# Attention, expert layer and MLP on one core: copies, clears and loads of the first two heads in other places

### Which function is being tuned?

```python
# q, k, v: (4, 8, 576, 64)
scores = scale * np.matmul(q, k.transpose(0, 1, 3, 2))
scores = np.where(block_i >= block_j, scores, -1e9)      # blocks of 64
attn = np.exp(scores - scores.max(-1, keepdims=True))
attn = attn / (attn.sum(-1, keepdims=True) + 1e-09)
x = np.matmul(attn, v)                                   # -> (2304, 512)
logits = x @ w_gate + np.log1p(np.exp(x @ w_noise)) * noise
# top 2 of 8 experts: out += weight * (relu(x @ w1[e]) @ w2[e])
h = out @ w_in
return (h * np.clip(h + 3.0, 0.0, 6.0) / 6.0) @ w_out
```

### What was edited?

The copies of the high parts of heads 0 and 1 go from VectorE to ScalarE, interleaved with its own conversions. Most clears of pads go from VectorE to GpSimd, ahead of the mask rows there; the clears of `v_aug` stay on VectorE, one half behind each of the first two heads' maxima. GpSimd's first mask select waits for one of the two fills in place of both. The gate product of the first pair is issued a turn later, between the maxima of head 1, and the maxima of head 1 don't wait for it any more. The second pair of q and k is loaded ahead of the transposed v, and the loads of v of the second pair and of the first four weight units are issued behind the copies of head 3 and head 4.

```diff
 # DMA queue (SP)
             load_qk(0)
             sp.dma_start(gate_raw[:], w_gates).then_inc(gate_loaded, 16)
+            load_qk(1)
             load_vt(0)
-            load_qk(1)
-            load_v(0)
             sp.wait_ge(rows_made, 2)
             ...
+            load_v(0)
             load_vt(1)
-            load_v(1)
-            sp.wait_ge(rows_sent, 32 * (RING - EARLY))
-            sp.wait_ge(rows_placed, 2 * EARLY)
-            for u in range(STG):
-                load_w((u, u, True), w_src(0, u))
             ...
             for h in range(2, BH):
                 copy_parts(h)
                 pair = h // 2
+                if h == 3:
+                    load_v(1)
+                if h == 4:
+                    sp.wait_ge(rows_sent, 32 * (RING - EARLY))
+                    sp.wait_ge(rows_placed, 2 * EARLY)
+                    for u in range(STG):
+                        load_w((u, u, True), w_src(0, u))
 # GpSimd
-            pool.wait_ge(rows_zeroed, 2)
+            g.memset(ones[:], 1.0).then_inc(ones_ready, 1)
+            g.memset(q_lh[:, :, S:SP_].bitcast(F32), 0.0)
+            g.memset(k_hl[:, :, S:SP_].bitcast(F32), 0.0)
+            for i in range(2):
+                g.memset(v_tr[i][:, S:SP_], 0.0)
+                g.memset(ex[i][:, EXC:EXW], 0.0)
+            g.memset(k_aux[0:DH, :, S:SP_].bitcast(F32), 0.0).then_inc(side_pads, 1)
+            pool.wait_ge(side_pads, 1)
             mq, mk = [x[0:32] for x in mask_src]
+            pool.wait_ge(rows_zeroed[0], 1)
             ...
+            pool.wait_ge(rows_zeroed[1], 1)
             pool.wait_ge(rows_made, 1)
 # ScalarE
+            def early_k(h):
+                a.activation(k_aux[0:DH, h, 0:S], k_raw[0][0:DH, h, :], ACT.Copy).then_inc(early_high, 1)
+            def early_q(h):
+                a.activation(q_lh[DH:P, h, 0:S], q_raw[0][:, h, :], ACT.Copy).then_inc(early_high, 1)
             for h in range(3):
                 high_q(h)
+                if h < EARLY:
+                    early_k(h)
                 high_k(h)
+                if h < EARLY:
+                    early_q(h)
 # VectorE
             for h in range(EARLY):
                 mask_rows(h)
-                high_copies(h)
             ...
                 row_max(h, 2, 0)
+                row_max(h, 3, 1)
+                if h < EARLY:
+                    clear_v(h)
                 if h == 0:
-                    other_pads()
-                row_max(h, 3, 1)
-                if h % 2 == 0:
+                    place_gates()
+                if h == 1:
+                    v_gates(0)
+                elif h % 2 == 0 and h > 0:
                     v_gates(h // 2)
 # TensorE
                         if h >= 1:
                             pe.wait_ge(max_done, 5 * h)
+                        if h >= 2:
                             pe.wait_ge(vg_done, (h + 1) // 2)
             ...
-                pe.wait_ge(max_done, 10 * pair + (2 if pair else 5))
+                pe.wait_ge(max_done, 10 * pair + (2 if pair else 7))
             ...
-                    if h % 2 == 0 and h >= 0:
+                    if h == -1:
+                        v_gates(0)
+                    elif h % 2 == 0 and h >= 0:
                         v_gates((h + 2) // 2)
             ...
                     maxima(h + 2, (1,))
-                    if h == -2:
-                        v_gates(0)
```

More of the change, by code:

```diff
@@ L216, in build_attention_moe @@
         pads_ready = sem("pads_ready")
+        side_pads = sem("side_pads")
+        v_cleared = sem("v_cleared")
+        v_pads = sem("v_pads")
+        ones_ready = sem("ones_ready")
         gates_zeroed = sem("gates_zeroed")
@@ L223, in build_attention_moe @@
         rows_sent = sem("rows_sent")
-        rows_zeroed = sem("rows_zeroed")
+        rows_zeroed = [sem(f"rows_zeroed{n}") for n in range(2)]
         noise_loaded = [sem(f"noise_loaded{b}") for b in range(B)]
@@ L599, in _ @@
                 low_parts(h)
-            g.memset(ones[:], 1.0).then_inc(const_step, 1)
-            steps[0] += 1
-            pool.wait_ge(const_step, steps[0])
+            pool.wait_ge(ones_ready, 1)
             then(g.affine_select(out=before[:], in_=ones[:], compare_op=ALU.is_gt, fill=0.0,
@@ L837, in mask_rows @@
                     d.tensor_tensor(dst[AUX:MROW + 1, r, :], mask_src[n], mask_src[n], ALU.max).then_inc(rows_placed, 1)
[L839 to L844, removed]
             for n, (src, fill) in enumerate(zip(mask_src, ((1.0, 0.0, 0.0), (NEG, 1.0, 0.0)))):
@@ L848, in _ @@
                 d.memset(src[32:33, 0:S], fill[1])
-                d.memset(src[32:33, S:SP_], fill[2]).then_inc(rows_zeroed, 1)
+                d.memset(src[32:33, S:SP_], fill[2]).then_inc(rows_zeroed[n], 1)
             d.memset(q_aux[0:DH, :, S:SP_].bitcast(F32), 0.0)
@@ L853, in _, with clear_v, place_gates @@
             dve.wait_ge(pads_ready, 2)
+            for n in range(2):
+                dve.wait_ge(rows_zeroed[n], 1)
             for h in range(EARLY):
                 mask_rows(h)
-                high_copies(h)
[L858 to L874, removed]
+            def clear_v(i):
+                d.memset(v_aug[i][BLK:P, :, FULL, :], 0.0)
+                d.memset(v_aug[i][0:BLK, :, FULL, DH:ON], 0.0)
+                d.memset(v_aug[i][:, :, 0:FULL, DH:ON], 0.0)
+                d.memset(v_all[i][:, 2 * NT * ON:], 0.0).then_inc(v_cleared, 1)
+                dve.wait_ge(v_cleared, i + 1)
+                d.memset(v_aug[i][:, :, 0:FULL, DH:DH + 1], 1.0)
+                d.memset(v_aug[i][0:BLK, :, FULL, DH:DH + 1], 1.0).then_inc(v_pads, 1)
+                dve.wait_ge(v_pads, i + 1)
+            def place_gates():
                 dve.wait_ge(gates_zeroed, 1)
@@ L1221, in v_gates @@
                 pe.wait_ge(vt_loaded[pair % 2], 16 * (pair // 2) + 16)
-                pe.wait_ge(max_done, 10 * pair + (2 if pair else 5))
+                pe.wait_ge(max_done, 10 * pair + (2 if pair else 7))
                 if pair == 0:
                     pe.wait_ge(gate_placed, 2)
+                    pe.wait_ge(side_pads, 1)
                 for t in range(NT):
@@ L1275, in scores @@
                         if h == 0:
-                            pe.wait_ge(pads_ready, 6)
+                            pe.wait_ge(side_pads, 1)
                     if 4 * h + n >= 3:
@@ L1292, in outputs @@
                         pe.wait_ge(v_loaded[pair % 2], 48 * (pair // 2) + 48)
+                        if h == 0:
+                            pe.wait_ge(v_pads, 2)
                         pe.wait_ge(vg_done, pair + 1)
```

### Where does the old version spend its time?

The page is one execution under the profiler, slowest core; times in us unless marked ns, Lnnn a source line. Parts: engine busy times, 40 slices in busy tenths (PEclk is TensorE's granted clock), DMA queues, the critical chain, the costliest instruction groups (busy, mean ns, idle before and its releaser), DMA issues.

```text
span 1233.2 us, 18242 instructions
## 1 busy us (share of the span) xinstructions
PE 1141.1 (93%) x6652; PEld 1041.9 (84%) x6653; DVE 502.9 (41%) x1019; ACT 405.1 (33%) x759; POOL 255.1 (21%) x260
## 2 busy tenths in 40 slices
PE   2999989993999999999999999669999999999998
PEld 2998989992888898989898988559999999999997
DVE  7456546554334333343333343434333333333322
ACT  2555444530323233332323232323322222222222
POOL 5656575832201010101011010131010010100000
PEclk9999989995899999999999999969999999999999
DMA  8577655510534343525253433341110111100000
GB/s 223 138 193 184 164 135 131 141 50 26 189 114 154 128 149 115 178 87 194 99 182 102 162 129 134 119 145 35 43 30 23 43 35 43 32 28 0 26 1 26
DMA packets 83445, 127.27 MB, mean 103 GB/s; under 512 B 30460, under 2 KB 39676, under 8 KB 83392
## 3 DMA queue, kind: packets, MB, share of 16 engines
q1 hardware_dynamic: 71536, 94.85, 26.5%
q0 software_dynamic: 6480, 21.24, 5.7%
q10 hardware_dynamic: 5376, 10.49, 2.3%
HBM read 86.91 MB, written 30.45 MB: 95 GB/s over the span
## 4 chain that ended last, share of the span: by engine, by line
PE 86%; DVE 5%; POOL 3%; DMA 2%; issue 1%; ACT 1%; SPq 0%; ACTq 0%; POOLq 0%; DVEq 0%
PE bank L1179 23%; PE bank L1181 23%; PE bank L1180 23%; PE bank L1299 7%; PE bank L1214 2%; PE bank L1283 2%; PE bank L1282 2%; PE bank L1226 1%; POOL row_tok L627 1%; PE bank L1351 1%; POOL col_hot L626 1%; PE bank L1408 1%; DMA v_aug<-in_v 1%; PE bank L1262 1%; DMA gb<-y_slots,route_tok 1%
## 5 line engine op out<-in xcount | busy, mean ns | idle before, releaser
L1299 PE MATMUL bank<-v_aug,ex 128*128 128x128 f32 x960 | 133.5, 283 | 6.2 <-DMA v_aug<-in_v 6.2
L1150 DVE SCALAR_TENSOR_TENSOR gg<-tt,bank 128x384 f32<-128x384 f32 x96 | 53.2, 554 | 207.5 <-ACT tt L810 207.5
L1299 PEld LDWEIGHTS bank<-v_aug,ex 128*128 128x128 f32 x960 | 125.9, 197 | 9.0 <-DMA v_aug<-in_v 6.5
L887 DVE TENSOR_REDUCE negmax<-bank 128x1 fp32r<-128x576 f32 (+4 forms) x160 | 83.8, 541 | 104.8 <-PE bank L1214 104.4
L810 ACT ACTIVATE tt<-bank 128x384 f32<-128x384 f32 x96 | 47.2, 492 | 235.3 <-PE bank L1181 235.3
L714 ACT ACTIVATE ex<-bank 128x448 f32<-128x448 f32 (+2 forms) x128 | 60.9, 502 | 96.5 <-PE bank L1283 96.5
L1094 DVE SCALAR_TENSOR_TENSOR ht0l<-bank,ht0h 128x320 fp32r<-128x320 f32 x64 | 30.8, 491 | 141.4 <-ACT ht0h L763 141.4
L1214 PE MATMUL bank<-k_aux,q_aux 96*128 96x288 f32 (+2 forms) x192 | 61.3, 376 | 26.1 <-DVE negmax L887 14.6
L652 POOL COPY idx<-idx_all 128x5 int32 (+1 forms) x9 | 1.7, 187 | 390.2 <-issue 390.2
L1179 PE MATMUL bank<-xth,wa 128*128 128x320 f32 x256 | 80.1, 313 | 1.5 <-DVE xtl L1075 1.5
L1180 PE MATMUL bank<-xtl,wa 128*128 128x320 f32 x256 | 79.6, 311 | 0.0
(11 more groups left out here) (204 smaller groups left out, 2972.9 us busy)
## 6 DMA issues: line engine op xcount, KB each, us to landing
stage<-in_moe_w SPq DMA_DIRECT2D x64, 512.0 KB, 3.8
y_slots<-zeros SPq DMA_DIRECT2D x40, 256.0 KB, 3.8
k_raw<-in_k_t SPq DMA_DIRECT2D x30, 288.0 KB, 5.0
y_slots<-ybuf ACTq DMA_DIRECT2D x8, 768.0 KB, 3.6
v_tr<-in_v_t SPq DMA_DIRECT2D x16, 288.0 KB, 5.0
out<-obuf SPq DMA_DIRECT2D x6, 768.0 KB, 3.3
q_raw<-in_q_t SPq DMA_DIRECT2D x15, 288.0 KB, 4.0
k_aux<-k_hl SPq DMA_DIRECT2D x30, 144.0 KB, 2.3
```

Of the source, the lines that this page charges most:

```text
L887: d.reduce_max(negmax[h % 2][:, at[0], at[1]:at[1] + 1], max_view(t), AX.X, negate=True).then_inc(max_done, 1)
L1150: d.scalar_tensor_tensor(out=gg[f % 2][:], in0=tt[:], scalar=1.0, in1=bank[:, 3 + f % 4, 0:T2], op0=ALU.min, op1=ALU.mult).then_inc(g_read ...
L1299: last = t_.matmul(bank[:, O_BANK + i, t * ON:t * ON + WN], ex[h % 2][:, at:at + P], v_all[pair % 2][:, v_at:v_at + WN], start=c == 0, sto ...
```

### How fast was the old version?

| | |
|---|---|
| time, median of three | 1234.73 us |
| the profiled execution: its time, its span | 1234.93 us, 1233.2 us |
| TensorE busy, share of the span | 1141.1 us, 93% |
| VectorE / ScalarE / GpSimd busy | 502.9 / 405.1 / 255.1 us |
| mean granted TensorE clock, of full speed | 0.968 |
| chain that ended last: TensorE / VectorE / GpSimd / DMA | 86% / 5% / 3% / 2% |

### What did the forecast say?

TensorE, full from 34 us, was taken as the bound, so only its earlier start could win: 6.3 us plus about 3.5 from the clears, less about 1.5, net put at 8 us; likeliest 1226.5 us, range 1222.5 to 1232 us.

### What happened to the run time?

The kernel needs nearly the same time, 0.37% less.

The change took the kernel from 1234.86 to 1231.30 us (medians of nine runs each): a ratio of 0.9963, 95% interval 0.9955 to 0.9972, so 3.6 us faster.

The account below looks back on a forecast made before the run.

Parts of the forecast that it names:

- TensorE waits for VectorE's maxima of head 0 before it runs full: Before 34 us: TensorE waits for head 0's maxima, 8.3 us at the first and 3.9 us behind the clears.
- The first maximum moves up by 6.3 us: VectorE's start: without copies the first maximum gains 1.5 + 3.75 us, plus about 1 us from mask rows starting sooner.
- slowed to 1.85 us beside GpSimd: VectorE's copies filling 13.89 to 17.64 us, ahead of the first maximum: two, slowed to 1.85 us each beside GpSimd.
- The clears give 3.5 us: Between head 0's maxima: removing the clears gives about 3.5 of the 3.9 us, so head 1 starts some 9.8 us earlier.
- About 1.5 us comes back, the gate product neither wins nor loses: Beside head 1's first maximum, v_aug clears and gate placing cost about 1.5 us; the 2.47 us gate product is neutral by head 2.
- I expect 0 to 2 us of stalls from the weights, since loads are issued two turns ahead: Moved 2 MB of first weights delay q and k, then ScalarE and maxima rows: 0 to 2 us expected, 10 us at worst.
- in which TensorE hardly works: The weights' old stretch, moving 291 GB/s with TensorE hardly working; they enter one moving 134 GB/s for head loads.
- Carried to the end by a full TensorE: From the start to the kernel's end: the net gain of 8 us is kept because TensorE is full.

### Why was the prediction right in direction and range, and too high in the gain?

The change won more at the start than was forecast, 10.66 us and not 8, and lost most of that again, 8.0 us where 0 to 2 were allowed. That the time still fell into the range is partly luck, since the two misses have opposite signs. The main cause of the measured 3.6 us is a gain and a loss: head 4 begins 10.66 us earlier, and 5.84 us are given back at head 5 because 2 MB of weights are queued ahead of q and k of heads 6 and 7; another 2.2 us are lost at head 29, where nothing was forecast. With q and k put ahead of the weights, and nothing else altered, head 5 began 11.17 us earlier than before the change and the kernel took 1225.49 us in place of 1231.30.

- "TensorE waits for VectorE's maxima of head 0 before it runs full": right. The wait at the first maximum fell from 8.3 to 2.5 us, and the 3.9 us behind the clears vanished.
- "The first maximum moves up by 6.3 us": it moved by 7.73 us, 17.64 to 9.91. The copies were the larger part: with them back on VectorE and the rest of the change kept, the first maximum came at 18.73 us and the kernel took 1238.91 us. Head 1's mask copies were both expected to stay slow, and the first took 0.82 us: it started at 7.12 us, just ahead of GpSimd's first subtraction.
- VectorE's copies "slowed to 1.85 us beside GpSimd": right, but which engine is slowed goes by the order of the starts here. The VectorE copy that started together with a GpSimd subtraction, at 9.23 us before the change, took 0.75 us, and the subtraction took 2.00 us. The copy that started 0.03 us behind one, at 7.22 us in the run with the copies back on VectorE, took 1.97 us, and the subtraction 1.40. ScalarE's copies took 0.68 us while GpSimd ran the same subtractions. The Trainium skill, SBUF — State Buffer, "SBUF: two separate sides", says that VectorE and GpSimd share one pair of ports under an exclusive lock, which the one that starts first holds for its whole instruction, and that ScalarE never waits on anyone; the traces agree with those durations.
- "The clears give 3.5 us": head 0's last maximum ended at 13.35 us in place of 24.41, 11.06 us earlier, so the clears gave 3.33 beyond the 7.73; no run put them back alone. Head 1 then began 14.01 us earlier and not 9.8, since the gate product no longer stands ahead of it; the sums meet again at head 2.
- "About 1.5 us comes back, the gate product neither wins nor loses": right in its sum by head 2, which began 9.82 us earlier, 1.24 less than the 11.06. Not foreseen in it was that the gate placing took 1.52 us beside a GpSimd subtraction, where it had taken 0.41. Then 0.84 us more came by head 3, since TensorE's matmuls came to their shorter durations at an earlier head: the first six output matmuls of head 0 took 0.88 us where they had taken 1.32 (the granted clock reads 1.00 in both stretches, so the rows don't say why). So the start gave 10.66 us, not 8, and 11.17 us in the run with q and k ahead of the weights.
- "I expect 0 to 2 us of stalls from the weights, since loads are issued two turns ahead": this step failed. The mechanism was named rightly, the sequence too (weights, then q and k, then ScalarE, then the row of maxima), but it cost 5.84 us. The lead doesn't cover the queue: k landed 8.7 us after its issue and ScalarE waited 3.60 us. Nor did the weights leave a stretch "in which TensorE hardly works": it was busy for 4.28 of 9.00 us there. And the price of a stall was taken as the stall alone: TensorE stood 2.46 us, and its work from 43 to nearly 50 us ran at the lower clock, 8.41 us up to head 5 in place of 5.03, which makes up the other 3.4 us. The Trainium skill, TensorE: Matmul & The Clock Gate, "The HAM clock gate", says that an idle TensorE falls to half its clock and needs activity to return; the trace agrees, with a granted clock of 0.52 of full speed between 45 and 50 us.
- "Carried to the end by a full TensorE": true from head 5 to 28, where the lead stays between 4.0 and 5.1 us. At head 29, 2.2 us more were lost. TensorE waits there for v, 1.82 us after the change and 1.25 before, and afterwards its granted clock falls in the one (0.75 from 235 to 240 us) and stays at 1.00 in the other. In the run with q and k ahead of the weights the same place lost 3.2 us against the kernel before (a wait of 2.8 us). No run isolates this; why v comes late there is open.

By these terms the time would be 1234.9 − 10.7 + 5.8 + 2.2, that is 1232.2 us, against 1231.3 measured.

Leaving the weights in their old place wouldn't have kept the gain: with the earlier start they delayed the second and third pairs' data, head 3 began 7.1 us later than in the changed kernel, and the kernel took 1232.91 us. And moved alone, without the earlier start, they made the kernel before slower, 1240.51 us. The burst cost in either place ahead of q and k; behind them it cost nothing at head 5.

### What carries over to other kernels?

An idle start hides bulk loads; whoever shortens it must look for what was hidden there and put it behind the loads that the next stage waits for, in the queue's order, as reordering one burst was worth more here than the net of the whole change. Price a stall on TensorE with the slow stretch that can follow it: 2.46 us of standing still cost 5.84 here, 3.4 of them at the lower clock, while 1.15 us in the kernel before with its weights moved alone cost 1.37 and left the clock at 1.00. And a short copy beside GpSimd's two-input work belongs on ScalarE when that has time: 0.68 us there, up to 1.97 us on VectorE.

### What did the runs show that was not expected?

Starting GpSimd's work earlier made VectorE's copies slower: with the copies left on VectorE all four took 1.83 to 1.97 us, where the kernel before had two at 0.75 and two near 1.85, and the rest of the change then ended as a loss, at 1238.91 us. GpSimd's first subtraction then started 0.03 us ahead of the first copy; before, it had started together with the second.
